# Attention products in two insertions a unit, and squares in four places

**Profiler page.** The page is one execution under the profiler, slowest core; times in us unless marked ns, Lnnn a source line. Parts: engine busy times, 40 slices in busy tenths (PEclk is TensorE's granted clock), DMA queues, the critical chain, the costliest instruction groups (busy, mean ns, idle before and its releaser), DMA issues.

```text
span 1062.9 us, 25961 instructions
## 1 busy us (share of the span) xinstructions
PE 1033.9 (97%) x10320; PEld 890.9 (84%) x10320; DVE 653.7 (61%) x1711; ACT 505.6 (48%) x1134; POOL 6.8 (1%) x34
## 2 busy tenths in 40 slices
PE   7889999999999999999999999999999999999998
PEld 6777778788878878888888888999989999999897
DVE  7999987888788878887876344333324333343333
ACT  6776666556555555556555434332323323233222
POOL 2000000000000000000000000000000000000000
PEclk9999999999999999999999999999999999999999
DMA  6641102111211121121200610101001010010000
GB/s 179 196 136 39 39 17 68 39 39 39 70 39 42 48 59 49 50 54 60 48 17 2 228 69 25 35 1 60 1 1 60 1 60 1 1 59 0 30 0 30
DMA packets 65699, 52.91 MB, mean 50 GB/s; under 512 B 29233, under 2 KB 58033, under 8 KB 65585
## 3 DMA queue, kind: packets, MB, share of 16 engines
q1 hardware_dynamic: 65152, 51.04, 16.4%
q10 hardware_dynamic: 432, 0.30, 0.1%
HBM read 41.88 MB, written 9.44 MB: 48 GB/s over the span
## 4 chain that ended last, share of the span: by engine, by line
PE 79%; DVE 11%; ACT 6%; issue 3%; DVEq 0%; POOL 0%; ACTq 0%; POOLq 0%
PE psum L786 24%; PE psum L788 23%; PE psum L787 23%; ACT rz L974 3%; PE psum L618 2%; DVE rd L1315 1%; PE psum L610 1%; PE psum L694 1%; DVE w_lo L1471 1%; PE psum L699 1%; DVE g_lo L1471 1%; PE psum L728 1%; PE psum L767 1%; DVE state L1386 1%; PE psum L771 1%
## 5 line engine op out<-in xcount | busy, mean ns | idle before, releaser
L949 ACT CAST g_hi<-g_full 128x512 fp32r<-128x512 f32 x168 | 104.2, 620 | 361.6 <-PE psum L788 207.2
L1471 DVE TENSOR_TENSOR g_lo<-g_full,g_hi 128x512 fp32r<-128x512 f32 x168 | 115.8, 689 | 220.4 <-ACT g_hi L949 220.4
L786 PE MATMUL psum<-x_hi,w_hi 128*128 128x512 f32 x432 | 177.4, 411 | 2.3 <-issue 1.3
L788 PE MATMUL psum<-x_hi,w_lo 128*128 128x512 f32 x432 | 169.6, 393 | 0.0
L787 PE MATMUL psum<-x_lo,w_hi 128*128 128x512 f32 x432 | 169.2, 392 | 0.0
L788 PE MATMUL psum<-w_hi,g_lo 128*128 128x384 f32 x384 | 128.9, 336 | 0.0
L786 PE MATMUL psum<-w_hi,g_hi 128*128 128x384 f32 x384 | 128.8, 335 | 0.0
L787 PE MATMUL psum<-w_lo,g_hi 128*128 128x384 f32 x384 | 128.6, 335 | 0.0
L974 ACT ACTIVATE rz<-rd,head_mask 96x256 f32<-96x256 f32 x220 | 100.0, 503 | 21.6 <-DVE rd L1315 21.2
L786 PEld LDWEIGHTS psum<-x_hi,w_hi 128*128 128x128 f32 x432 | 81.5, 189 | 19.8 <-issue 2.1
L1536 DVE SCALAR_TENSOR_TENSOR g_full<-psum,g_full 128x512 f32<-128x512 f32 x96 | 65.9, 687 | 52.1 <-ACT g_full L1198 52.1
(11 more groups left out here) (139 smaller groups left out, 1792.5 us busy)
## 6 DMA issues: line engine op xcount, KB each, us to landing
w_raw<-in_moe_w_out SPq DMA_DIRECT2D x7, 768.0 KB, 7.7
vt<-in_v SPq DMA_DIRECT2D x48, 96.0 KB
vn<-in_v SPq DMA_DIRECT2D x48, 96.0 KB, 2.6
x_scratch<-x_out SPq DMA_DIRECT2D x18, 256.0 KB, 2.3
x_in<-x_scratch SPq DMA_DIRECT2D x6, 768.0 KB, 4.7
out_y<-o_sb SPq DMA_DIRECT2D x5, 768.0 KB, 4.0
rt<-in_r SPq DMA_DIRECT2D x39, 96.0 KB
kt<-in_k SPq DMA_DIRECT2D x39, 96.0 KB
```

The source lines that it names most:

```text
L786: mm(o, a_hi, b_hi, start=first, stop=False, skip_group_check=True)
L788: return mm(o, a_lo, b_hi, start=False, stop=last, skip_group_check=True)
L949: return nc.scalar.copy(hi, src).then_inc(ready, 1)
L1471: return tt(lo, src, hi.bitcast(F32), SUB).then_inc(ready, 1)
```

**Timings so far.**

| what | value |
|---|---|
| time, median of 3 (lowest to highest) | 1065.53 us (1064.57 to 1066.27) |
| profiled execution: its time, its span | 1064.42 us, 1062.9 us |
| busy: TensorE, VectorE, ScalarE | 1033.9 us (97%), 653.7 us (61%), 505.6 us (48%) |
| of 105 us in the third chunk's stretch (195 to 300 us): TensorE, VectorE, ScalarE | 103.23, 84.69, 60.83 us |
| of 100 us in the last pair (750 to 850 us): TensorE, VectorE, ScalarE | 99.99, 36.40, 31.63 us |
| granted TensorE clock, mean | 0.997 |
| mean recorded matmul, 128x512 (L788, weights lo) and 128x384 | 393 ns, 335 to 336 ns |
| from start to start in a steady run: 128x512 (806.85 to 808.89 us, 9 matmuls), 128x384 (802.69 to 804.77 us, 12) | 0.227 us, 0.173 us |
| chain of waits by engine | TensorE 79%, VectorE 11%, ScalarE 6%, issue 3% |

**Reference program.**

```python
def _attn_ref(r, k, v, w, u):            # B 4, H 8, S 768, D 48
    state = np.zeros((B, H, D, D))
    for t in range(S):
        kt, vt, rt, wt = k[:, :, t], v[:, :, t], r[:, :, t], w[:, :, t]
        cur = np.einsum('bhd,bhe->bhde', u[None] * kt, vt)
        y[:, :, t] = np.einsum('bhd,bhde->bhe', rt, state + cur)
        state = wt[:, :, :, None] * state + np.einsum('bhd,bhe->bhde', kt, vt)
    return y

def _moe_ref(x, w_gate, w_val, w_out):   # x 3072 x 384, inner width 1536
    gate = 1.0 / (1.0 + np.exp(-(x @ w_gate)))
    return gate * (x @ w_val) @ w_out

def _moe2_ref(x, w_in, w_out):           # inner width 2048
    r = np.maximum(x @ w_in, 0.0)
    return (r * r) @ w_out

# attention, then y as (tokens, 384) through _moe_ref, then through _moe2_ref
```

**Patch.** In a unit of attention the products that were inserted behind slots 0, 1, 5, 6 and 8 go into two insertions, behind slots 5 and 8. Behind slot 5 stand the key-value product of the unit before (now in the bank of the value product, for which it waits on `g_ready`), the pairs of all levels and the transposes of the keys; behind slot 8 the transposes of the next unit's `rf` and `tb`, `attend`, and the transposes of the next unit's `kg` (now in the bank FAR). Unit 0 of a chunk keeps its `kg` transposes ahead of slot 1, and unit 3 has no next unit in slot 8. ScalarE takes `kg` in slot 0, and VectorE's `next_state` goes from slot 4 to slot 6. In the last pair TensorE takes four blocks upwards, then four downwards; the squares and their parts have four places instead of two, of which two lie where `x_hi` and `x_lo` were, and the waits follow. VectorE's part of the last pair (not shown) is changed in the same way as ScalarE's.

```diff
         x_lo = common.put("x_lo", [P, KC, TOK], F32R)
         rd_early = Region(common.at - 4 * TOK).put("rd_early", [HD, B, C])
+        late = Region(x_at)
+        q_full = late.put("q_full", [P, 2, TOK])
+        q_hi = late.put("q_hi", [P, 2, TOK], F32R)
+        q_lo = late.put("q_lo", [P, 2, TOK], F32R)
+        assert late.at <= common.at
         g_full = common.put("g_full", [P, 2, TOK])
         g_hi = common.put("g_hi", [P, 2, TOK], F32R)
         g_lo = common.put("g_lo", [P, 2, TOK], F32R)
...
         def rd_of(n):
             return rd_early if in_first_chunk(n) and n % 2 == 1 else rd_usual
+
+        QUAD = 4
+
+        def squares(f):
+
+            k = f % QUAD
+            return [x[:, k % 2, :] for x in ((g_full, g_hi, g_lo) if k < 2 else (q_full, q_hi, q_lo))]
         w3r = Region(w1.at)
         w3_hi = w3r.put("w3_hi", [P, KC, F2 * P], F32R)
...
             def pair_levels(n):
                 pe.wait_ge(taken_k.sem, taken_k.after(n, NL))
                 at_least(pe, far_ready, n)
-                for l in (6, 5, 4):
-                    pair_level(l)
-                at_least(pe, sup.sem, sup.after(n - 1, 3))
-                for l in (2, 3):
+                for l in reversed(LEVELS):
                     last = pair_level(l)
                 last.then_inc(lev_done, 1)
...
                               start=True, stop=True)
                 last.then_inc(kv_done, 1)
-            def attention(c, g, slot):
+            def attention(c, m, g, slot):
                 n = c * G + g
                 if slot == 1 and g == 0:
                     pe.wait_ge(xlo_ready, c * KC)
-                if slot == 0 and g > 0:
-
-                    transpose_block(rf, tr_rf, TR, [(blk.sem, blk_after(n, "rF3")), (kh_ready, n)])
-                    at_least(pe, y_ready, n)
+                    transpose_block(kg, tr_kg, TR, [(blk.sem, blk_after(n, "kG0")), (td_ready, n + 1)])
+                elif slot == 5:
+                    pe.wait_ge(g_ready, m * F1 + FPU * g + 2)
+                    key_value(n - 1, (g - 1) % 2, VAL)
+                    pair_levels(n)
+                    transpose_keys(n)
+                elif slot == 8 and g == G - 1:
+                    pe.wait_ge(kh_ready, n + 1)
+                    pe.wait_ge(ysm.sem, ysm.after(n, 7))
+                    pe.wait_ge(y_ready, n)
+                    transpose_x(c, 0)
+                    attend(n, c, g)
+                elif slot == 8:
+                    transpose_block(rf, tr_rf, TR, [(blk.sem, blk_after(n + 1, "rF3")), (kh_ready, n + 1)])
+                    pe.wait_ge(near.sem, near.after(n, 12))
                     nc.tensor.transpose(psum[0:HD, MISC, TB_COLS], tb[:, :, :], ident[:, :]).then_inc(tr_tb, 1)
-                elif slot == 1:
-
-                    transpose_block(kg, tr_kg, TR, [(blk.sem, blk_after(n, "kG0")), (td_ready, n + 1)])
-
-                    key_value(n - 1, (g - 1) % 2)
-                elif slot == 5:
-                    pair_levels(n)
-                elif slot == 6:
-                    transpose_keys(n)
-                elif slot == 8:
-                    if g == G - 1:
-                        pe.wait_ge(kh_ready, n + 1)
-                        pe.wait_ge(ysm.sem, ysm.after(n, 7))
-                        pe.wait_ge(y_ready, n)
-                        transpose_x(c, 0)
                     attend(n, c, g)
+                    transpose_block(kg, tr_kg, FAR, [(blk.sem, blk_after(n + 1, "kG0"))])
             def transpose_next(n, tb_bank):
...
                         first = g == 0 and slot == 1
                         if first:
-                            attention(c, g, slot)
+                            attention(c, m, g, slot)
+                        if slot == 7:
+                            pe.wait_ge(sup.sem, sup.after(c * G + g - 1, 3))
                         feed(m, FPU * g + slot // 3, slot % 3)
                         if not first:
-                            attention(c, g, slot)
+                            attention(c, m, g, slot)
                 transpose_rest(c, last)
                 down(m, F1 - 1)
...
                 if first_tile and f == 0:
                     pe.wait_ge(x2_ready, NC * KC)
                 pe.wait_ge(qlo_ready, t * F2 + f + 1)
+                _, s_hi, s_lo = squares(f)
                 for j in range(J):
                     if f == 0 and j < J // 2:
                         at_least(pe, o_ready, t * (J // 2))
                     elif f == 0:
                         at_least(pe, o_ready2, t * (J // 2))
                     cols = slice(j * P, (j + 1) * P)
-                    last = three(psum[:, j, 0:DM], g_hi[:, f % 2, cols], g_lo[:, f % 2, cols],
+                    last = three(psum[:, j, 0:DM], s_hi[:, cols], s_lo[:, cols],
                                  w4_hi[:, f, :], w4_lo[:, f, :], f == 0, f == F2 - 1)
                     if at_end:
                         last.then_inc(end_done, 1)
...
                     last.then_inc(out_done, 1)
             def tile(t, parity, first_tile=False):
-                for f in range(0, F2, 2):
-                    hidden(t, f, parity)
-                    if first_tile and f == 0:
-                        down(NC - 1, F1 - 1)
-                    hidden(t, f + 1, parity)
-                    if f > 0:
-                        project(t, f - 2, first_tile)
-                        project(t, f - 1, first_tile)
-                    elif not first_tile:
-                        project(t - 1, F2 - 2, False)
-                        project(t - 1, F2 - 1, False)
+                for f0 in range(0, F2, QUAD):
+                    for f in range(f0, f0 + QUAD):
+                        hidden(t, f, parity)
+                        if first_tile and f == 0:
+                            down(NC - 1, F1 - 1)
+                    for f in range(f0, f0 + QUAD):
+                        if f0 > 0:
+                            project(t, f - QUAD, first_tile)
+                        elif not first_tile:
+                            project(t - 1, F2 + f - QUAD, False)
             tile(0, 0, first_tile=True)
             tile(1, 1)
             with pe.Fori(1, NC // 2) as t2:
                 tile(t2 * 2, 0)
                 tile(t2 * 2 + 1, 1)
-            project(NC - 1, F2 - 2, False)
-            project(NC - 1, F2 - 1, False, at_end=True)
+            for f in range(F2 - QUAD, F2):
+                project(NC - 1, f, False, at_end=f == F2 - 1)
...
                 n = c * G + g
                 if slot == 0:
                     take_rf(n, TR)
+                    act.wait_ge(y_done, n)
                     take_totals(n, MISC)
+                    take_kg(n, FAR)
                 elif slot == 1:
-                    take_kg(n, TR)
                     set_aside(n, 2)
                 elif slot == 2:
                     set_aside(n, 3)
...
             def tile(t, parity, first_tile=False, last_tile=False):
                 for f in range(F2):
                     F = t * F2 + f
-                    if f == 1 and not first_tile:
+                    s_full, s_hi, _ = squares(f)
+                    if f == QUAD and not first_tile:
                         take_result(t - 1)
                     act.wait_ge(h_done, F + 1)
-                    at_least(act, qlo_ready, F - 1 if f > 0 else F)
+                    at_least(act, qlo_ready, F + 1 - QUAD if f >= QUAD else t * F2)
                     if first_tile and f < 2:
                         act.wait_ge(down_done, NC * F1 - 1 + f)
-                    nc.scalar.activation(g_full[:, f % 2, :], psum[:, h_bank(f), :], ACT.Relu).then_inc(relu_ready, 1)
+                    nc.scalar.activation(s_full, psum[:, h_bank(f), :], ACT.Relu).then_inc(relu_ready, 1)
                     act.wait_ge(q_ready, F + 1)
-                    at_least(act, out_done, F - 1 if f > 0 else F)
-                    split_hi(g_hi[:, f % 2, :], g_full[:, f % 2, :], qhi_ready)
+                    if f >= QUAD:
+                        act.wait_ge(out_done, F + 1 - QUAD)
+                    elif not first_tile:
+                        act.wait_ge(out_done, t * F2 + f + 1 - QUAD)
+                    split_hi(s_hi, s_full, qhi_ready)
                     if first_tile and f == 0:
                         store_tile(NC - 1)
                     if f == 8 and not last_tile:
...
                 elif slot == 4:
                     decay_state(n - 1, (g - 1) % G)
                     next_level(n, 6)
-                    next_state(n - 1, (g - 1) % G)
                 elif slot == 5:
                     result_in_blocks(dve, tt, n, c, g, 0)
                     feed_lo(m, FPU * g + 1)
                 elif slot == 6:
+                    next_state(n - 1, (g - 1) % G, VAL)
                     result_in_blocks(dve, tt, n, c, g, 1)
                     near_weights(n)
                 elif slot == 8:
```

(9 more changed lines are left out.)

**Effect.** Slower: a run takes 2.1% more time than it did.

The changed kernel takes 1086.99 us (median of 4 runs, 1084.54 to 1089.75) against 1065.05 us before (median of 4): the ratio is 1.0206, with a 95% interval from 1.0179 to 1.0233, so it is 22 us slower. The profiled execution spans 1085.1 us against 1062.9 us, and the mean granted clock of TensorE is 0.986 against 0.997.

A forecast was written before the change was run, and what follows sets the result against it. The prediction took TensorE to bound the kernel: 10 us of new waits, less 5.5 us for fewer insertions and 1.5 us in the last pair, gave +3 us, 1068.5 us, between 1059 and 1074.

The forecast's parts named there:

- the right side: The whole kernel was forecast slower, by 3 us to 1068.5 us, with a chance of 0.45 for slower.
- Bound: TensorE was taken to bound the kernel: busy 97% of the span, 512-column matmuls starting 0.227 us apart.
- The wait in an ordinary unit: At the key-value product ending slot 5, TensorE waits 0.5 us a unit for VectorE, 10 us in 20 units.
- if unit 0 waits like the others: Condition on the 10 us of waits: unit 0 of a chunk also waits 0.5 us for VectorE's product.
- The term that was missing: the clock: The prediction's sum held no term for a change of TensorE's clock.
- The saving of merged insertions: In attention, 50 insertions fewer in five chunks, about 0.11 us each, save 5.5 us.
- the prediction's strongest way to the other side: Transposes a slot earlier let VectorE's level chain run ahead; the wait vanishes, 7 us are kept: 1058.5 us. Faster: chance 0.30.
- The last pair: In the last pair of layers, 24 of 48 alternations between 384 and 512 columns go, saving 1.5 us.

**Why the prediction named the right side and missed the size.**

The main cause of the 22 us is one new wait of TensorE, and where it stands: the key-value product was put at the front of the insertion behind slot 5, into the bank of the value product, so that it must wait for VectorE's product of gate and value, which VectorE makes only after its whole chain of levels. With the wait put behind the pairs and the transposes of the keys, and nothing else altered, the kernel took 1064.0 us instead of 1087.0, against 1065.0 before the change.

- **Bound.** The prediction said that TensorE bounds the kernel, and that a wait put onto it counts in full. That held.
- **The wait in an ordinary unit.** It was forecast at 0.5 us, from VectorE's chain (8.75 us) against TensorE's four slots (8.25 us). Measured: 0.49 us in units 1 to 3 of the second to the fourth woven chunk. This term was right.
- **The step that failed: "if unit 0 waits like the others".** It does not. The prediction set VectorE's 8.75 us against four slots of TensorE, but in unit 0 of a chunk one of these four, slot 2, is empty: the first block of a chunk has no block before it whose product downwards would be due. In the third woven chunk TensorE's matmuls from there to the insertion start at 298.20 us, the last of them at 304.10 us: 5.90 us, where an ordinary unit has 7.94 us (325.62 to 333.56 us). VectorE's second product ends 8.99 us behind the start of these matmuls (307.19 us), and 8.77 us in the ordinary unit. The two differences, 2.04 and 0.22 us, make 2.26 us, and the wait of 2.76 us exceeds the 0.49 us of an ordinary unit by 2.27 us. This is read from the trace and the code; no run filled the empty slot. Units 1 and 2 of the first woven chunk are late for another reason: VectorE splits weights between its two products, which lie 9.59 us apart there instead of 7.82.
- **What these places cost.** In all seven, five units 0 and these two, TensorE already waited before the change, for ScalarE's last copy: 0.83 to 1.59 us each, 7.6 us together. After the change it came there some 0.7 us sooner (the key-value product, 0.62 us, had gone from slot 1) and waited for something later (in the third woven chunk the product ends 1.2 us behind the copy, 307.19 against 306.03 us): 2.64 to 3.63 us each, 20.3 us together. The other thirteen waits make the remaining 6.5 of 26.8 us. With the wait moved in unit 0 alone the kernel took 1076.9 us, 10 us less.
- **The term that was missing: the clock.** The prediction put it at nothing. After six of these seven long waits TensorE ran at half its clock: in the third woven chunk the pairs took 2.79 us instead of 1.83, with a granted clock of 0.82 and 0.83 over 20 us. With the waits filled by idle products, and TensorE as late as in the changed kernel, the clock stayed at full and the kernel took 1079.2 us: the half clock cost 7.8 us. The Trainium skill, "TensorE: Matmul & The Clock Gate", section "HAM oscillation — how this bites in real kernels", tells of a kernel in which idle gaps between bursts of matmuls send the clock back to half. The trace agrees, with gaps shorter than the section's: of the four gaps of 2.64 to 2.86 us at unit 0 of the second to the fifth woven chunk three were followed by pairs at half clock, the 2.78 us of the fifth were not, and neither were the 0.49 us of the ordinary units.
- **The saving of merged insertions.** It was put at 0.11 us for each of three insertions. With the wait out of the way a unit lasts 24.00 us instead of 24.30, which is that size. But the whole change without the bad wait is only 1 us faster than before (1064.0 against 1065.0 us), and not the 6.5 us of the prediction's strongest way to the other side, by which the wait would vanish (1058.5 us). Two things stand against it. In unit 0 TensorE reaches the pairs sooner and waits the longer for VectorE and ScalarE (in the third woven chunk 1.73 us with the wait moved, 1.08 us before). And the clock still falls more often than before: the mean granted clock of the runs with the wait moved is 0.992 in the median, against 0.996 before, and those at 0.994 took 1060.9 to 1061.5 us. How much each of the two takes was not tried.
- **A smaller cost.** Behind a wait the eight key-value products step over 0.85 us, behind other small products 0.62 us.
- **The last pair.** Forecast 1.5 us, measured 1.3 us in the trace of the changed kernel (from the first block upwards to the last block downwards 401.90 and 400.62 us).

The account: waits of 26.8 us in place of 7.6 us are 19.2 us, the clock 7.8 us, the slower key-value products 4.6 us (0.23 us in 20 units); the savings, 0.3 us in 15 units and 1.3 us in the last pair, take back 5.8 us. That is 25.8 us, where 21.9 us lie between the medians: together the terms are good to some 4 us. What unit 0 saves is not in the sum, and the clock's 7.8 us count from a kernel that kept its full clock there, while the kernel before fell to 0.83 once (110 to 120 us). The sum of the prediction had 10 us for the first of these and nothing for the second.

**What to carry to other kernels.**

When a small product moves to another place in an in-order program, ask for every kind of unit, not for the typical one, when its last operand is ready and when the engine that waits for it arrives; an empty slot brings it there sooner. Such places, units at the edge of a chunk and those that share an engine with other work, are found in the list of waits of the kernel before, as entries that look harmless. Inside an insertion put first what has been ready longest and last what waits for the longest chain. A wait on TensorE can cost more than its length when the clock falls behind it, so read the granted clock of the stretch before taking the idle time for the whole loss.

**What the runs showed of the hardware.**

Idle gaps of TensorE of 2.64 to 3.63 us were followed by half clock in six of seven places; behind the seventh, of 2.78 us, the clock stayed at full. Shorter gaps went both ways. With the wait moved, gaps of 1.47 to 1.73 us in the second to the fifth woven chunk were followed by full speed (key-value products of 0.84 us), while gaps of 1.55 to 1.73 us in the first were followed by half clock (1.48 and 1.49 us, a granted clock of 0.83 over the 10 us around each), and so was a gap of 1.59 us in the kernel before (0.83 over 110 to 120 us). So the length of a single gap did not settle here whether the clock fell. Filling the seven long gaps with 2.39 us of useless products each made the kernel 7.8 us faster, though the products do nothing. Breaking a stream of 512-column matmuls for an insertion costs about 0.1 us beside the insertion's own work (an estimate: a unit of 24.30 us became 24.00 us with three breaks less), and halving the alternations between 512 and 384 columns saved 0.26 us in a tile of 66.7 us.
